# Two chained MLPs after a token mixing: the first MLP's curve as relu, square and one combined min-and-max, in place of a separate clamp operation

**Trace summary.** One profiled execution on the slowest core, in us unless ns is written; L12 is line 12 of the kernel. 1 busy time (PEld: TensorE's weight loads), 2 busy tenths in 40 slices (PEclk: granted clock), 3 DMA queues, 4 the chain that ended last, 5 costly groups with the idle time before them and its releaser, 6 DMA issues.

```text
span 1192.2 us, 15852 instructions
## 1 busy us (share of the span) xinstructions
PE 1181.7 (99%) x5262; PEld 977.6 (82%) x5262; DVE 1040.0 (87%) x1715; ACT 797.1 (67%) x1411; POOL 41.6 (3%) x42
## 2 busy tenths in 40 slices
PE   8999999999999999999999999999999999999998
PEld 7878788888888888888888888888888888888887
DVE  8999798998989889898998989989898898977765
ACT  5676667677666766667667666676667666677654
POOL 4431000000000000000000000000000000000000
PEclk9999999999999999999999999999999999999999
DMA  8310102011020110202001020110201101010001
GB/s 234 112 50 14 38 2 63 1 20 45 8 58 1 26 39 11 54 1 43 21 16 49 5 61 1 20 45 8 57 1 25 40 11 17 1 27 10 4 1 27
DMA packets 112422, 37.74 MB, mean 32 GB/s; under 512 B 101338, under 2 KB 107990, under 8 KB 112340
## 3 DMA queue, kind: packets, MB, share of 16 engines
q1 hardware_dynamic: 112196, 36.54, 12.9%
q10 hardware_dynamic: 144, 0.20, 0.0%
HBM read 24.89 MB, written 6.29 MB: 26 GB/s over the span
## 4 chain that ended last, share of the span: by engine, by line
PE 91%; DVE 6%; ACT 2%; issue 1%; DMA 0%; SPq 0%; DVEq 0%; ACTq 0%
PE hidden L452 45%; PE sum_tail L487 9%; PE sum_main L483 9%; PE sum_main L486 9%; PE sum_main L482 9%; PE sum_tail L484 9%; DVE act_lo L813 2%; DVE act_full L838 1%; DVE act_full L856 1%; ACT act_hi L624 1%; PE hidden L496 0%; DVE product L736 0%; DMA x_win<-in_x 0%; DVE curve L835 0%; ACT curve L636 0%
## 5 line engine op out<-in xcount | busy, mean ns | idle before, releaser
L624 ACT ACTIVATE act_hi<-act_full 128x512 fp32r<-128x512 f32 x496 | 313.1, 631 | 274.5 <-DVE act_full L838 218.9
L813 DVE TENSOR_TENSOR act_lo<-act_full,act_hi 128x512 fp32r<-128x512 f32 x496 | 340.8, 687 | 55.5 <-ACT act_hi L624 48.4
L838 DVE TENSOR_TENSOR act_full<-hidden,curve 128x512 f32<-128x512 f32 x256 | 174.6, 682 | 42.0 <-ACT curve L636 41.8
L452 PE MATMUL hidden<-in_hi,up_hi 128*128 128x512 f32 x512 | 200.5, 392 | 4.0 <-issue 1.7
L452 PE MATMUL hidden<-in_tail,up_tail_hi 128*128 128x512 f32 x512 | 199.6, 390 | 1.1 <-DVE in_tail L761 1.1
L452 PE MATMUL hidden<-in_lo,up_hi 128*128 128x512 f32 x512 | 199.3, 389 | 0.0
L452 PE MATMUL hidden<-in_hi,up_lo 128*128 128x512 f32 x512 | 199.2, 389 | 0.0
L452 PE MATMUL hidden<-in_tail,up_tail_lo 128*128 128x512 f32 x512 | 199.2, 389 | 0.0
L487 PE MATMUL sum_tail<-act_lo,down_tail 128*128 128x512 f32 x511 | 198.8, 389 | 0.0
L483 PE MATMUL sum_main<-act_hi,down_lo 128*128 128x512 f32 x511 | 198.8, 389 | 0.0
L486 PE MATMUL sum_main<-act_lo,down_hi 128*128 128x512 f32 x511 | 198.8, 389 | 0.0
(11 more groups left out here) (104 smaller groups left out, 1108.6 us busy)
## 6 DMA issues: line engine op xcount, KB each, us to landing
x_win<-in_x SPq DMA_DIRECT2D x14, 960.0 KB
out<-raw_up SPq DMA_DIRECT2D x360, 16.0 KB, 1.5
in_lo<-result SPq DMA_DIRECT2D x224, 16.0 KB, 1.8
raw_down<-in_moe_w_out SPq DMA_DIRECT2D x8, 384.0 KB, 4.7
raw_up<-in_moe_w_in SPq DMA_DIRECT2D x8, 256.0 KB, 3.3
raw_up_tail<-in_moe_w_in SPq DMA_DIRECT2D x16, 128.0 KB, 4.4
logits<-in_weight_gen SPq DMA_DIRECT2D x16, 112.0 KB, 2.1
end_main<-result SPq DMA_DIRECT2D x112, 16.0 KB, 1.8
```

What stands on the lines that cost most here:

```text
L452: last = nc.tensor.matmul(bank[:, :], w[m][:, c * P:(c + 1) * P], v[m][b][:, :], start=k == 0, stop=k == 4)
L624: nc.scalar.activation(act_hi[q % 4][:, :], ph.act(q)[:, :], ACT.Copy).then_inc(act_hi_ready, 1)
L813: nc.vector.tensor_tensor(act_lo[q % 4][:, :], ph.act(q)[:, :], act_hi[q % 4][:, :].bitcast(FP32), ALU.subtract).then_inc(act_lo_ready, 1)
L838: nc.vector.tensor_tensor(act_full[q % 2][:, :], h[:, :], c[:, :], ALU.subtract).then_inc(act_ready, 1)
```

**Timings so far.**

| what | value |
|---|---|
| median of 3 runs | 1194.08 us (1194.04 to 1194.19) |
| profiled execution, its own time | 1194.04 us |
| its span | 1192.2 us |
| PE busy | 1181.7 us, 99% |
| DVE busy | 1040.0 us, 87% |
| ACT busy | 797.1 us, 67% |
| POOL busy | 41.6 us, 3% |
| PE's granted clock | 1.00 of full speed throughout |
| chain that ended last | PE 91%, DVE 6%, ACT 2%, issue 1% |

**Reference program.**

```python
# x: (2, 4096, 192); weight_gen: (2, 4096, 8, 7); w_in: (192, 2048); w_out: (2048, 192); all float32
def attn(x, weight_gen):                  # 8192 tokens out
    w = softmax(weight_gen, axis=-1)      # 7 taps for each of 8 heads
    return sum over k of w[..., k] * x_padded[:, s + k]      # causal window, per head

def moe(x, w_in, w_out):                  # the first MLP
    h = x @ w_in
    neg, pos = h <= -1.0, h >= 1.0
    g = np.where(pos, h, np.where(neg, 0.0, (h + 1.0) ** 2 / 4.0))
    return g @ w_out

def moe2(x, w_in, w_out):                 # the second MLP
    h = x @ w_in
    return (h - np.tanh(h)) @ w_out

return moe2(moe(attn(x, weight_gen)))
```

**Patch.** In FIRST halves ACT now does relu and then square with no wait for DVE between them (it waits for its own relu), and DVE does `max(min(square, 1), hidden)` as one operation with two arithmetic steps. The minimum is taken after the square and not before it. The `direct` halves do the same: ACT takes relu from their `hidden`, and DVE no longer clamps it. The order of everything else on each engine stays.

```diff
@@ scalar engine: run @@
-                    if not ph.direct:
-                        act.wait_ge(hidden_ready, n + 1)
-                        if n >= 2:
-                            act.wait_ge(act_ready, n - 1)
-                        if ph.kind == FIRST:
-                            nc.scalar.activation(c[:, :], h[:, :], ACT.Relu, bias=0.5, scale=0.5).then_inc(curve_ready, 1)
-                        else:
-                            nc.scalar.activation(c[:, :], h[:, :], ACT.Tanh).then_inc(curve_ready, 1)
+                    act.wait_ge(hidden_ready, n + 1)
+                    if n >= 2:
+                        act.wait_ge(act_ready, n - 1)
+                    if ph.kind == FIRST:
+                        nc.scalar.activation(c[:, :], h[:, :], ACT.Relu, bias=0.5, scale=0.5).then_inc(curve_ready, 1)
+                    else:
+                        nc.scalar.activation(c[:, :], h[:, :], ACT.Tanh).then_inc(curve_ready, 1)
                     if ph.kind == FIRST and q > 0:
                         hi(ph, q - 1)
...
                     if ph.kind == FIRST:
-                        act.wait_ge(clamp_ready, ph.l0 + q + 1)
-                        scale, shift = (0.5, 0.5) if ph.direct else (1.0, 0.0)
-                        nc.scalar.activation(c[:, :], c[:, :], ACT.Square, bias=shift,
-                                             scale=scale).then_inc(square_ready, 1)
+                        act.wait_ge(curve_ready, n + 1)
+                        nc.scalar.activation(c[:, :], c[:, :], ACT.Square).then_inc(square_ready, 1)
@@ vector engine: run @@
-                    if ph.direct:
-
-                        dve.wait_ge(hidden_ready, n + 1)
-                        nc.vector.tensor_scalar(c[:, :], h[:, :], -1.0, 1.0, op0=ALU.max,
-                                                op1=ALU.min).then_inc(clamp_ready, 1)
-                    else:
-                        dve.wait_ge(curve_ready, ph.c0 + q + 1)
-                    if ph.kind == FIRST and not ph.direct:
-                        nc.vector.tensor_scalar_min(c[:, :], c[:, :], 1.0).then_inc(clamp_ready, 1)
                     if ph.kind == SECOND:
+                        dve.wait_ge(curve_ready, n + 1)
...
                         dve.wait_ge(square_ready, ph.l0 + q + 1)
-                        nc.vector.tensor_tensor(ph.act(q)[:, :], h[:, :], c[:, :],
-                                                ALU.max).then_inc(act_ready, 1)
+                        nc.vector.scalar_tensor_tensor(ph.act(q)[:, :], c[:, :], 1.0, h[:, :], op0=ALU.min,
+                                                       op1=ALU.max).then_inc(act_ready, 1)
```

More of the change, by code:

```diff
@@ L134, in mixing_and_mlps @@
         curve_ready = sem("curve_ready")
-        clamp_ready = sem("clamp_ready")
         square_ready = sem("square_ready")
@@ L213, in __init__ @@
                 self.l0, self.chunks = tile.s * CH + first, chunks
-                self.direct, self.c0 = direct, 0
+                self.direct = direct
                 self.attention, self.flip, self.flip_at = attention, flip, flip_at
@@ L275, in mixing_and_mlps @@
                         end=(tile_of(TILES - 2), None)[h]) for h in range(2)]
[L277 to L280, removed]
         block = ctx.enter_context(nc.Block())
```

**Outcome.** New time over old: 0.9981, so close to no change.

The changed kernel takes 1191.83 us (median of 20 runs, 1191.66 to 1193.03) where the kernel before takes 1194.18 us (20 runs, 1193.88 to 1195.05): 2.35 us less. The ratio is 0.9981, with a 95% interval of 0.9974 to 0.9988. That is the 1191.8 us of the prediction almost to the digit, but the parts of its sum are not all as predicted, as the last sections show.

The account below looks back on a forecast made before the run. PE was taken to bound the kernel where most of the change acts, so only the first 130 us could move: 1.2 + 0.3 + 0.4 + 0.4 = 2.3 us, 1194.1 - 2.3 = 1191.8 us, range 1190.2 to 1193.9 us.

Parts of the forecast that it names:

- the steady stretch buys nothing: From 140 to 1140 us PE is never idle, so clamps removed from DVE there gain nothing and ACT's relu and square cost nothing.
- the gaps add up: In the first 130 us, four groups of PE idle time each yield their own share, 2.3 us in all.
- The middle conversion: At PE's 1.7 us gap ending at 73.97 us, before the second MLP's first matmul: 1.2 us won.
- The first chunk's act_lo: At PE's early 1.2 us gap: 0.3 us won, as the chain relu, square, maximum, high part, low part stays.
- The act_full gap: At PE's early 0.4 us wait for act_full: all 0.4 us won.
- The input tail: At PE's early waits for the input tail, 1.1 us together: 0.4 us won.
- The 4.4 us: Upper limit of the gain: PE's early gaps of 1.7, 1.2, 0.4 and 1.1 us together.
- ACT, with a relu more beside its weight splits, becomes the late engine in part: In tile 0 the clamp's work moves to ACT, which also splits weights, so not all of 4.4 us is won.
- even costs 2 us: Strongest opposing case: ACT falls behind in the direct halves and the next, the 1.7 us gap grows some 2 us, 1196 us.

**Why the prediction was right in its sum, and where its steps were wrong.**

**The main cause.** The kernel is 2.35 us faster because DVE had been late in the first 130 us, and there the sixteen chunks of tile 1's first MLP now cost it a clamp less each. With the change in these sixteen chunks alone the kernel took 1192.11 us, 1.94 us less than before; with the change in tile 0 alone 1193.85 us, 0.20 less, which is within that run's noise; with both, and all 28 later halves as they were, 1192.01 us. When a minimum of the same kind and length was put back on DVE in tile 1, with ACT not waiting for it, the kernel took 1197.30 us, so DVE's work alone undoes the gain. It overshot, though, to 3.24 us slower than before, and only part of that excess has a row: one `act_lo` that met an operation of POOL took 1.78 us in place of 0.68. When the minimum put back in tile 1 had eight columns and ACT had to wait for it, the kernel took 1193.05 us and the gain at the largest gap stayed, so the wait was not what had made that gap; whether it has a part in the two later ones (0.75 and 0.61 us, of which 0.29 and 0.02 were left) is open.

**That the steady stretch buys nothing: right.** From 140 to 1140 us PE starts 4413 matmuls before and after, with DVE's work down from 883 to 808 us. Off the critical path, 75 us of DVE time were worth zero.

**That the gaps add up, each with a share of its own: this step failed.** The second MLP's first matmul, at 74 us, waits for the middle conversion, which turns the first MLP's sums into the second MLP's inputs. In every kernel tried PE stood idle there and started 0.1 us after the conversion had landed, and in the profiles before and after the change no ACT or DVE operation from 60 us to the conversion waited for PE. So what PE wins or loses before 74 us doesn't reach the end; only the conversion's own time does. It landed at 73.04 in place of 73.97 us, which is 0.80 us sooner once the 0.13 us by which PE began its first chunk earlier is taken off. The prediction had 1.2 us for this gap, and added 0.3 us for an earlier one and a share of the input tail. By gaps the books are these, and they show where each term came out:

- The middle conversion, taken for 1.2 of a 1.7 us gap: the gap shrank by 1.05 us, to 0.6. Of that, 0.26 us is PE arriving late and not the conversion coming early. The conversion's first step still begins 5.2 us after the sum it needs.
- The first chunk's act_lo, taken for 0.3 us: 0.19 us, hardly clear of what varies, as one kernel with tile 0 unchanged was ahead by 0.14 us there. The 1.2 us gap stayed 1.2 us, since it is the chain relu, square, maximum, high part, low part.
- The act_full gap, taken for 0.4 us: undersized, 0.78 us. The profile shows one idle time of 0.4 us, but PE also lost 0.13 us at each of the two chunks after it, and 0.16 us of the first delay are hidden in the modelled end of the matmul before. The spacing of the chunks (2.79, 2.39, 2.40 us before, all 2.27 after) shows it, the list of waits does not. The first of these, before the change:

```profile
99.08 0.39 PE L452 MATMUL hidden<-in_hi,up_hi 128*128 128x512 f32 x1
...
101.87 0.50 PE L452 MATMUL hidden<-in_hi,up_hi 128*128 128x512 f32 x1 [0.36 <-DVE act_full L856]
```

- The input tail, the DVE step that completes a tile's inputs (`in_tail`) and that the tile's first chunk needs, taken for 0.4 us won as one term: at 130 us it won 0.58 us, and at 55 us, where tile 1's is made, the change lost 0.45 us. Of these 0.32 are merely PE's earlier lead given back and 0.13 are a later tail, and the gap at 74 us swallowed the loss.

The sum 0.19 - 0.45 + 1.05 + 0.78 + 0.58, with 0.07 just after 140 us, is 2.2 us. Told by what reaches the end, it is 0.8 us at the conversion and 1.4 us after it, where the prediction had some 1.5 before and in that gap and 0.4 to 0.8 after it. That its 2.3 us is so close is luck: a term that was too small offset others that were too large. The 4.4 us that it called the most that the change can win was no true bound either: it counted four groups of idle times, and at act_full alone PE was delayed by 0.78 us where they show 0.4.

**That ACT, with a relu more beside its weight splits, becomes the late engine in part, or even costs 2 us: in part right, at a small price.** From 13 to 62 us ACT's work rose from 34.2 to 40.5 us of 49. The later tail at 55 us leads back to it. Before the change, and after it:

```profile
51.32 1.30 POOL L433 TENSOR_TENSOR up_tail_lo<-raw_up_tail,up_tail_hi 128x512 fp32r<-128x512 f32 x1 [1.41 <-ACT up_tail_hi L570]
52.07 0.59 DVE L703 TENSOR_SCALAR total<-total 128x32 f32<-128x32 f32 x1
...
53.89 0.69 DVE L761 TENSOR_TENSOR in_tail<-sum_tail,in_tail 64x512 fp32r<-64x512 f32 x1
```

```profile
51.46 1.29 POOL L427 TENSOR_TENSOR up_tail_lo<-raw_up_tail,up_tail_hi 128x512 fp32r<-128x512 f32 x1 [1.62 <-ACT up_tail_hi L564]
51.69 1.10 DVE L694 TENSOR_SCALAR total<-total 128x32 f32<-128x32 f32 x1
...
54.02 0.69 DVE L752 TENSOR_TENSOR in_tail<-sum_tail,in_tail 64x512 fp32r<-64x512 f32 x1
```

The small softmax operation on `total` takes 0.17 to 0.18 us where no POOL operation is near. Here it began inside one in both kernels, 0.38 us sooner after the change, and ended 0.04 us after that operation's end both times (52.66 and 52.79 us). POOL was 0.14 us later after the change because ACT's weight split ahead of it was (50.77 in place of 50.63 us), and the tail was 0.13 us later. With the change in tile 0 alone the loss at 55 us is there too (a gap of 0.31 us at 54.83); with the change in tile 1 alone there is none. No run tried this chain by itself.

**What to carry to other kernels.**

Count the bound engine's instructions per stretch before costing anything: where that count doesn't change, the time freed on another engine is worth nothing, and what is left to win is the sum of the bound engine's delays, here a few us of 1194. Don't add up what several gaps could give before asking which of them a later gap swallows: where the bound engine waits for a chain that does not itself wait for it, only that chain's time counts. Look at which stage makes the engine in question late, and change it there alone if the new form has a cost elsewhere. And weigh a gap by the spacing of the bound engine's work, not by the list of waits, which misses delays shorter than the modelled overlap.

**What the runs showed of the hardware that was not expected.**

**Some DVE operations that meet one of POOL's last until that ends, and longer.** Removing the clamp moved the token products to where POOL splits weights. The same product before (first fence) and after (second):

```profile
24.92 1.28 POOL L433 TENSOR_TENSOR up_lo<-raw_up,up_hi 128x512 fp32r<-128x512 f32 x1 [3.64 <-ACT up_hi L570]
...
26.25 0.94 DVE L728 TENSOR_TENSOR result<-x_win,probs 128x768 f32<-128x768 f32 x1
```

```profile
24.31 1.28 POOL L427 TENSOR_TENSOR up_lo<-raw_up,up_hi 128x512 fp32r<-128x512 f32 x1 [3.20 <-ACT up_hi L564]
24.54 1.87 DVE L719 TENSOR_TENSOR result<-x_win,probs 128x768 f32<-128x768 f32 x1
```

Before, it started 0.05 us after POOL's end and took 0.94 us. After, it started 0.23 us into POOL's operation and ended 0.82 us after it, that is, it waited and then ran. The Trainium skill, "SBUF — State Buffer", section "Who interferes with whom", says that a DVE instruction with two SBUF inputs contends with a GpSimd one that reads SBUF, through a port pair that it calls an exclusive lock; one with at most one SBUF input, outside the modes that use both ports, does not contend. For operations with two inputs the traces agree: act_lo took 0.68 us beside POOL in the direct halves, where one input lies in PSUM (at 49.07 us before, inside an operation from 48.61 to 49.91), and 1.22 us beside it in tile 1 after the change, where both are in SBUF (at 65.74). The combined operation, with one input in each, kept its 0.68 us throughout. A single SBUF input alone is no safeguard: the clamp of tile 1 took 0.41 to 0.43 us undisturbed and 0.91 to 1.14 us in the four cases where most of it lay beside a POOL operation. Whether it ran in one of the modes that use both ports, no run shows. From 13 to 140 us the sixteen token products took 21.2 us after against 15.8 before: 5.4 us of some 21 that the clamps had cost DVE there came back as waiting for POOL.

**PE's clock can fall after 3.2 us of idle time, and does not always.** With DVE's work put back in tile 1, PE was idle for 3.17 us and its granted clock then read 0.59 and 0.55 for 4 us, near the lower level of 1.2 GHz; the chunk begun there took 1.59 us longer. By the one run that kept its clock, little of that reached the end: the nine runs of this kernel with a mean clock of 0.997 or 0.998 took 1197.20 to 1198.02 us, the only one at 1.000 took 1197.13 us. With the work put back in tiles 0 and 1, PE was idle for 3.16 us before 80.40 us, and the clock read 1.00 in every stretch around it. The Trainium skill, "TensorE: Matmul & The Clock Gate", section "Part 1: The HAM clock gate (the "warmup" mystery)", calls throttled the default state, which activity releases; the trace agrees in that the drop followed idle time and ended under load. In the profiles before and after the change, with no early gap above 1.7 us, it read 1.00 throughout.

**A DVE operation of 8 columns is not free:** a minimum of 64x8 took 0.17 us where no POOL operation overlapped it, and one of 64x512 took 0.42 to 0.43 us: a 64th of the columns, two fifths of the time.
